# The first tile of a two-layer FFN kernel: halo transfers, split of the seven taps, and order of the first roundings changed

**Profile.** One profiled execution on the slowest core, in us unless ns is written; L12 is line 12 of the kernel. 1 busy time (PEld: TensorE's weight loads), 2 busy tenths in 40 slices (PEclk: granted clock), 3 DMA queues, 4 the chain that ended last, 5 costly groups with the idle time before them and its releaser, 6 DMA issues.

```text
span 1183.2 us, 27469 instructions
## 1 busy us (share of the span) xinstructions
PE 1160.4 (98%) x10102; PEld 1087.3 (92%) x10102; DVE 854.8 (72%) x1200; ACT 751.8 (64%) x1299; POOL 725.1 (61%) x554
## 2 busy tenths in 40 slices
PE   4999999999999999999999999999999999999998
PEld 3877899999999989989999998999999999898997
DVE  6779586886868779587795868868687695876443
ACT  4876665657566576666656666575665756666564
POOL 6787665565655656556565655656556565565554
PEclk9999999999999999999999999999999999999999
DMA  7321001000000001000010000100000010000000
GB/s 198 101 67 34 2 18 35 18 33 0 17 33 17 33 0 37 13 17 33 7 43 0 17 33 17 33 0 17 33 17 33 0 47 4 13 0 14 2 1 27
DMA packets 15694, 31.60 MB, mean 27 GB/s; under 512 B 1462, under 2 KB 9780, under 8 KB 15664
## 3 DMA queue, kind: packets, MB, share of 16 engines
q1 hardware_dynamic: 15664, 31.19, 8.2%
HBM read 24.89 MB, written 6.29 MB: 26 GB/s over the span
## 4 chain that ended last, share of the span: by engine, by line
PE 93%; POOL 3%; DVE 1%; ACT 1%; DMA 1%; SPq 1%; issue 0%; DVEq 0%; ACTq 0%
PE h L365 28%; PE acc L414 19%; PE h L382 15%; PE acc L395 12%; PE acc L424 10%; PE acc L404 7%; POOL g_lo L1113 2%; DMA stage_out<-in_moe_w_out 1%; POOL in_lo L1107 1%; PE acc L470 1%; PE acc L474 1%; ACT g_hi L686 0%; POOL out_lo L1107 0%; DVE g_full L952 0%; DVE pre L943 0%
## 5 line engine op out<-in xcount | busy, mean ns | idle before, releaser
L1113 POOL TENSOR_TENSOR g_lo<-g_full,g_hi 128x512 fp32r<-128x512 f32 x511 | 685.2, 1341 | 444.7 <-ACT g_hi L686 444.5
L686 ACT ACTIVATE g_hi<-g_full 128x512 fp32r<-128x512 f32 x512 | 322.6, 630 | 107.6 <-PE acc L424 99.9
L956 DVE SCALAR_TENSOR_TENSOR g_full<-pre,h 128x512 f32<-128x512 f32 x256 | 174.1, 680 | 137.2 <-ACT pre L673 137.1
L943 DVE TENSOR_SCALAR pre<-h 128x512 f32<-128x512 f32 x240 | 165.8, 691 | 143.1 <-PE h L382 142.0
L670 ACT ACTIVATE pre<-pre 128x512 f32<-128x512 f32 x240 | 151.9, 633 | 168.8 <-DVE pre L943 166.6
L673 ACT ACTIVATE pre<-h 128x512 f32<-128x512 f32 x256 | 153.5, 600 | 129.1 <-PE h L382 125.9
L365 PE MATMUL h<-feed_hi,in_lo 64*128 64x512 f32 x512 | 203.5, 398 | 2.5 <-DVE g_full L952 1.7
L382 PE MATMUL h<-feed_hi,in_lo 64*128 64x512 f32 x512 | 203.6, 398 | 0.0
L395 PE MATMUL acc<-g_lo,out_tail 64*128 64x512 f32 x508 | 200.0, 394 | 2.2 <-POOL g_lo L1113 2.2
L382 PE MATMUL h<-feed_tail,in_tail_hi 64*128 64x512 f32 x512 | 201.5, 394 | 0.0
L404 PE MATMUL acc<-g_lo,out_tail 64*128 64x512 f32 x508 | 201.5, 397 | 0.0
(11 more groups left out here) (128 smaller groups left out, 3276.6 us busy)
## 6 DMA issues: line engine op xcount, KB each, us to landing
x_tile<-in_x SPq DMA_DIRECT2D x14, 960.0 KB
result<-o_tile SPq DMA_DIRECT2D x16, 384.0 KB, 2.3
stage_out<-in_moe_w_out SPq DMA_DIRECT2D x8, 384.0 KB, 4.6
stage_in<-in_moe_w_in SPq DMA_DIRECT2D x8, 256.0 KB, 2.8
gen<-in_weight_gen SPq DMA_DIRECT2D x16, 112.0 KB, 2.2
stage_tail<-in_moe_w_in SPq DMA_DIRECT2D x16, 64.0 KB, 2.8
stage_tail<-in_moe_w_in SPq DMA_DIRECT2D x8, 128.0 KB, 3.8
x_tile<-in_x SPq DMA_DIRECT2D x1, 768.0 KB
```

The source lines that it names most:

```text
L686: nc.scalar.activation(g_hi[:, f % RING, :], g_full[:, f % RING, :], ACT.Copy).then_inc(hi_ready, 1)
L943: nc.vector.tensor_scalar(pre[:, f % RING, :], h_bank[f % RING][:, :], 0.0, None, ALU.min).then_inc(min_ready, 1)
L956: nc.vector.scalar_tensor_tensor(out=g_full[:, slot, :], in0=pre[:, slot, :], scalar=1.0, in1=h_bank[slot][:, :], op0=ALU.min, op1=ALU.mul ...
L1113: nc.gpsimd.tensor_tensor(g_lo[:, slot, :], g_full[:, slot, :], g_hi[:, slot, :].bitcast(F32), ALU.subtract).then_inc(lo_ready, 1)
```

**Timings so far.**

| | before |
|---|---|
| median of 3 runs, us | 1185.46 (1184.07 to 1186.27) |
| the profiled execution's own time, us | 1184.77 |
| its span, us | 1183.2 |
| PE busy | 1160.4 us, 98% of the span |
| DVE, ACT, POOL busy | 72%, 64%, 61% |
| the chain that ended last | PE 93%, POOL 3%, DVE 1%, ACT 1%, DMA 1% |
| PE busy in 100 to 1180 us | 1078.44 of 1080 us |

**Computes.**

```python
w = np.exp(weight_gen - max); w = w / (sum + 1e-9)          # [B, S, 8 heads, 7 taps]
out = np.einsum('bshk,bskhg->bshg', w, windows_of_7_rows(x))
h = x @ w_in;  g = np.where(h > 0, h, np.exp(np.minimum(h, 0)) - 1);  y = g @ w_out
h = y @ w_in2; g = h * np.clip(h + 3, 0, 6) / 6;                      z = g @ w_out2
```

**Patch.** The halo of tile 0 comes in four parts for each half of its rows (48 and 15 partitions for each sequence) instead of 63 partitions; the near three rows stay in SyncE's queue (SP), the far three are issued by ACT. POOL takes three of the seven taps instead of two: it multiplies taps 5 and 2, adds them, and multiplies tap 0, and DVE adds both results. DVE's first multiply reads the softmax weights from SBUF and no longer from their copy in PSUM. The four main blocks are transposed into a PSUM bank of their own with a signal of their own (first_turned); ACT rounds x of tile 0 ahead of chunk 1's weights, and DVE may make feed_lo after the first of ACT's four roundings. The output weights of a chunk have a semaphore of their own, so ACT's first two roundings of a chunk don't wait for them, and the first matmuls wait for one and for two low parts of chunk 0. The 22 warm-up transposes become 18 pairs of 64-column matmuls and 5 pairs of 512-column matmuls, issued after chunk 0's first rounding.

```diff
 SIXTH = 1.0 / 6.0
-WARM_FROM = 11
-WARM_TURNS = 22
-FIRST_TAPS = [6, 3, 2, 1, 0]
-FIRST_POOL_TAPS = [5, 4]
+WARM_COLD = 18
+WARM_WIDE = 5
+FIRST_TAPS = [6, 4, 3, 1]
+FIRST_POOL_TAPS = [5, 2, 0]
 TAP_ORDER = [(0, False), (1, False), (2, False), (1, True), (3, False), (2, True), (4, False), (3, True),
...
                      for i in range(2)]
+        pool_taps.append(pre[:, 0:2, :].rearrange("p s c -> p (s c)")[:, 0:tile_rows * d_model])
...
         turned_tail = [a[:, P + cols:P + cols + cols // 2] for a in acc]
+        turned_first = acc[0][:, 0:cols]
+        turned_tail_first = acc[0][:, cols:cols + cols // 2]
...
+        halo_parts = [(s + first, s + last) for s in starts for first, last in ((1, 49), (49, per_batch))]
         def x_loads(t):
             if isinstance(t, int) and t == 0:
-                return 16 * batch
-            return 16 * (2 * batch + 1) + 16 * (t - 1)
+                return 16 * len(halo_parts)
+            return 16 * (len(halo_parts) + batch + 1) + 16 * (t - 1)
...
                 sp.dma_start(stage_out[:, slot, :, :],
-                             w_out[layer][:, n * chunk_steps:(n + 1) * chunk_steps, :]).then_inc(done, 16)
+                             w_out[layer][:, n * chunk_steps:(n + 1) * chunk_steps, :]
+                             ).then_inc(stage_out_loaded[slot], 16)
...
                 if t:
-                    sp.wait_ge(tap_pool, 2)
+                    sp.wait_ge(tap_pool, 4)
                     sp.wait_ge(att, (t - 1) * ATT_OPS + ATT_X)
...
                              ).then_inc(x_loaded if t else x_own, 16)
-                near = 0 if t else FIRST_TAPS[1]
                 if not t:
-                    for s in starts:
-                        sp.dma_start(x_tile[s + 1:s + per_batch, near:ahead, :],
-                                     x_rows[s:s + per_batch - 1, rows - ahead + near:rows, :]).then_inc(x_near, 16)
+                    for first, last in halo_parts:
+                        sp.dma_start(x_tile[first:last, halo // 2:halo, :], x_rows[first - 1:last - 1, rows - halo // 2:rows, :]
+                                     ).then_inc(x_near, 16)
+                    return
                 for s in starts:
-                    sp.dma_start(x_tile[s + 1:s + per_batch, 0:near or ahead, :],
-                                 x_rows[s:s + per_batch - 1, rows - ahead:rows - ahead + (near or ahead), :]
-                                 ).then_inc(x_loaded, 16)
+                    sp.dma_start(x_tile[s + 1:s + per_batch, 0:ahead, :],
+                                 x_rows[s:s + per_batch - 1, rows - ahead:rows, :]).then_inc(x_loaded, 16)
...
                     pe.wait_ge(g_ready, 2 * c + f % 2 - 3)
+                if part == 4 and isinstance(c, int) and c == 0:
+                    pe.wait_ge(stage_lo, 2)
                 if f == 0 and part == 0:
...
                 if f == 0 and part == 3:
-                    pe.wait_ge(hi_done, hi_parts * t + hi_parts)
+                    pe.wait_ge(hi_done, hi_parts * t + hi_parts - 1)
                 weight, moving = [(in_lo, feed_hi), (in_hi, feed_hi), (in_hi, feed_lo), (in_tail_hi, feed_tail),
...
                 w = slice(at * P, (at + 1) * P)
-                lo_done, lo_parts = (x_ready, 3) if layer == 0 else (y_ready, 2)
+                hi_done, lo_done, lo_parts, hi_parts = ((x_hi_ready, x_ready, 3, 4) if layer == 0
+                                                        else (y_hi_ready, y_ready, 2, 3))
                 if part == 0:
...
                     pe.wait_ge(lo_done, lo_parts * t + lo_parts)
+                if f == 0 and part == 4:
+                    pe.wait_ge(hi_done, hi_parts * t + hi_parts)
                 weight, moving = [(in_lo, feed_hi), (in_hi, feed_hi), (in_hi, feed_lo), (in_tail_hi, feed_tail),
...
-                        pe.wait_ge(stage_lo, 4 * (chunk0 + f // chunk_steps) + 2)
+                        pe.wait_ge(stage_lo, 4 * (chunk0 + f // chunk_steps) + 2 if chunk0 + f else 1)
                     if f > 0:
...
+            def warm(half, bank, n, weight, moving):
+                return nc.tensor.matmul(bank[:, 0:n], weight[half], moving[half], start=True, stop=True)
+            def warm_wide(pairs):
+                for _ in range(pairs):
+                    warm(lower, acc_main[1], cols, in_hi[:, 0, 0:P], in_hi[:, 0, 0:cols])
+                    warm(upper, acc_tail[1], cols, in_hi[:, 0, 0:P], in_hi[:, 0, 0:cols])
...
             pe.wait_ge(id_ready, 1)
-            pe.wait_ge(att, WARM_FROM)
-            for _ in range(WARM_TURNS):
-                nc.tensor.transpose(acc_main[1][:, 0:P], identity[:, :], identity[:, :])
+            for _ in range(WARM_COLD):
+                warm(lower, acc_main[1], tail, identity[:, :], identity[:, 0:tail])
+                warm(upper, acc_tail[1], tail, identity[:, :], identity[:, 0:tail])
+            pe.wait_ge(stage_hi, 1)
+            warm_wide(WARM_WIDE)
             pe.wait_ge(att, ATT_OPS - 1)
-            turn_whole(x_block, 0, x_turned, (att, ATT_OPS))
+            for j in range(tile_rows):
+                turn = nc.tensor.transpose(turned_first[:, j * P:(j + 1) * P], x_block(j), identity[:, :])
+            turn.then_inc(first_turned, 1)
+            pe.wait_ge(att, ATT_OPS)
+            for j in range(2):
+                turn = nc.tensor.transpose(turned_tail_first[:, j * P:(j + 1) * P], x_block(tile_rows + j), identity[:, :])
+            turn.then_inc(x_turned, 2)
             phase(0, 0, 0, 1, 1, None, x_turns(1, 0), 0)
...
                 if n % 4 == 0:
-                    act.wait_ge(stage_loaded[c % 2], 80 * (c // 2 + 1))
+                    act.wait_ge(stage_loaded[c % 2], 64 * (c // 2 + 1))
+                if n % 4 == 2:
+                    act.wait_ge(stage_out_loaded[c % 2], 16 * (c // 2 + 1))
                 loaded, hi, _ = weight_part(n)
...
             def round_x(t, side, feed, part):
-                if part == 0:
+                first = isinstance(t, int) and t == 0
+                main, tails = (turned_first, turned_tail_first) if first else (turned[side], turned_tail[side])
+                if part == 0 and first:
+                    act.wait_ge(first_turned, 1)
+                elif part == 0 or part == 1 and first:
                     act.wait_ge(x_turned, 2 * (t + 1))
                 if part == 0:
-                    src, dst = turned[side], feed_hi[feed][:, :]
+                    src, dst = main, feed_hi[feed][:, :]
                 elif part == 3:
...
                     u = part - 1
-                    src = turned_tail[side][u * tail:(u + 1) * tail, :].rearrange("p (c k) -> p c k", c=2)
+                    src = tails[u * tail:(u + 1) * tail, :].rearrange("p (c k) -> p c k", c=2)
                     dst = even_odd(feed_tail[feed][0:tail, :], u)
...
+            for first, last in halo_parts:
+                nc.scalar.dma_start(x_tile[first:last, 0:halo // 2, :], x_rows[first - 1:last - 1, rows - halo:rows - halo // 2, :]
+                                    ).then_inc(x_loaded, 16)
             soften(0)
             move_soft(0, soft_first)
-            for n in range(8):
+            for n in range(4):
                 cut_weight(n)
...
                 round_x(0, 0, 1, part)
+            for n in range(4, 8):
+                cut_weight(n)
...
                                 by_row = tap[:, k % 2, :].rearrange("p (r d) -> p r d", d=d_model)
-                                if isinstance(t, int) and t == 0:
-                                    dve.wait_ge(tap_pool, 3)
-                                    by_row = pool_taps[0].rearrange("p (r d) -> p r d", d=d_model)
                                 ins = nc.vector.tensor_tensor(dst, rows_sum[:, :, f_], by_row[:, :, f_], ALU.add)
                         else:
-                            if isinstance(t, int) and t == 0 and 0 < k < 3:
-                                dve.wait_ge(*[(x_near, 16 * batch), (x_loaded, x_loads(0))][k - 1])
                             if k == 0:
                                 need(5)
-                                if isinstance(t, int) and t == 0:
-                                    dve.wait_ge(x_cleared, len(starts))
-                                if isinstance(t, int) and t < 2:
-                                    dve.wait_ge(soft_moved, t + 1)
-                                if isinstance(t, int) and t == 0:
-                                    dve.wait_ge(x_own, 16)
-                                else:
-                                    dve.wait_ge(x_loaded, x_loads(t))
+                                if isinstance(t, int) and t == 1:
+                                    dve.wait_ge(soft_moved, 2)
+                                dve.wait_ge(x_loaded, x_loads(t))
                             elif k > 2:
...
                             dst = total if k == 0 else tap[:, k % 2, :].rearrange("p (g e) -> p g e", e=group)
```

(67 more changed lines are left out.)

**Forecast.** PE is full from 100 us, so only the first 50 us count. Chunk 2's load caps the 3.1 us earlier PE begin; the chain gains 0.3 + 1.0 to 1.5 us, 1.2 to 1.9 saved: 1183.7 us, range 1181.6 to 1185.4.

**Outcome.** New time over old: 0.9985, so close to no change.

The changed kernel took 1183.68 us, the median of 22 runs (1182.98 to 1184.71), beside 1185.49 us (1184.07 to 1186.59, 22 runs) for the kernel before. The ratio is 0.9985 with a 95% interval of 0.9979 to 0.9992: 1.81 us faster, 0.15%.

A forecast was written before the change was run, and what follows sets the result against it.

The forecast's parts named there:

- Only a part of the head start would reach the end: First 50 us: of PE's 3.1 us earlier begin, most is not kept; 1.2 to 1.9 us saved.
- the head start: First layer: PE begins at about 15.5 us, 3.1 us earlier than the 18.60 us before.
- the forecast limit: Weight loading: chunk 2 may load only when POOL has cut chunk 0; about 1.5 us of PE's earlier begin is lost.
- the forecast sum: Whole kernel: 1.2 to 1.9 us saved, from a chain gain of 0.3 + 1.0 to 1.5 us.
- PE begins at 15.5 us, 3.1 us earlier: First layer: earlier last steps of the sum, and feeds no longer behind chunk 1's weights or the tails, advance PE 3.1 us.
- the sum's last steps: Tile 0's sum before PE begins: its last steps start near 14 us instead of 16.20.
- POOL's three products and the sum: Tile 0 on POOL: about 6.3 us from the near halo rows, expected at about 7 us.
- Chunk 2's load takes half of the head start: Near 23 us: chunk 2's load waits for POOL's cut of chunk 0; about 1.5 us becomes longer PE idling.
- the forecast gain of 0.3 us: Chunk 2's load: its issue goes from 17.55 to about 17.3 us, a 0.3 us part of the chain's gain.
- POOL's cut of chunk 0: The step that lets chunk 2 load: at about 13.4 us where it was at 13.6, hardly moved.
- Four transfers land about 1 us ahead of the fifth: ACT's rounding of chunk 2: waiting only for the transfers before the last one is about 1 us less.
- A longer idle stretch of PE near 23 us, and the low clock stays: About 1.5 us becomes longer PE idling; the clock of 0.50 at 30 to 32 us stays, perhaps a few us earlier.

The follow-up runs named there:

- the kernel with both edits: The changed kernel with 24 transposes of 128 columns as warm-up and chunk 2 loaded early to free buffers: 1181.84 us, ratio 0.9974.

**Why the prediction was right, and which steps of it missed.**

**The main cause.** The changed kernel is faster because the chain from step 0's activations through ACT's rounding of weight chunk 2 to POOL's first low part of g (g_lo) runs earlier, and most of that hangs on one part of the change: ACT no longer waits for the chunk's output weights ahead of its first rounding. With that wait put back the kernel took 1184.95 us (ratio 0.9999, interval 0.9990 to 1.0008): ACT stood 1.38 us for them, g_lo came 1.35 us later, and 1.27 of the 1.81 us were lost, median against median. That part alone is not the gain either: in the kernel before, the same separation alone gave 0.36 us (1184.63 against 1184.99, ratio 0.9995, interval 0.9986 to 1.0004). So by the medians it takes the separation and the earlier step 0 together. How much the earlier step 0 adds is not settled: about 1 us by the medians, but at most 0.2 us by the traces, where g_lo stands at 25.01 us with the separation alone and at 24.82 in the changed kernel (25.39 before).

**Only a part of the head start would reach the end: right in size.** The forecast was 1.2 to 1.9 us out of a head start of 3.1 us; the medians differ by 1.81 us and lie within 0.1 us of 1183.7. The closeness is luck in good part. The head start was half as long, something else than the forecast limit took it, and 1183.7 lay near the top of the forecast sum.

**PE begins at 15.5 us, 3.1 us earlier: wrong, the step was mis-sized by half.** It began at 17.14, 1.46 us earlier. Of the 1.64 us that were missing, 0.5 us lay ahead of the sum's last steps, which began at 14.50 and not 14. The near halo rows were in use at 7.7 us and not 7.0. So their transfers in four parts brought nothing: POOL used these rows at 6.56 to 7.98 us in three traces with the old halo transfers and at 7.35 to 7.94 us in five with the new ones. POOL's three products and the sum took 6.4 us (7.74 to 14.14), the 6.3 that was forecast. The other 1.14 us lay between the last steps and PE's first matmul: 2.64 us (14.50 to 17.14) where 1.5 us were forecast and 2.40 us stood before. In it the four transposes took 1.12 us where they took 0.66 before. Even with quick transposes the way is 2.18 us (14.36 to 16.54, in the kernel with both edits), so rounding x ahead of chunk 1's weights saves 0.2 us and not 0.9. The softmax began later, too: its first step on the vector engine, which waits for the logits' transfer, came at 3.61 instead of 2.83. ACT issued four halo transfers from 0.75 to 2.73 us and its table load ended only at 4.03, but its exponential waited for the vector engine until 4.45.

**Chunk 2's load takes half of the head start: the step that failed.** In the changed kernel's trace ACT did not wait for that load at all; it rounded chunk 2 at 23.12 right behind its exponential. TensorE's pace took the head start before the load could: 512-column matmuls every 0.43 us from 17.14 to 21.3, the level of 1.2 GHz, though the profile's granted-clock column has 1.00 there. The replaced warm-up is the cause: with 24 transposes of 128 columns in its place the pace was 0.23 us at once and the first activation came 1.51 us earlier. The idle gap of 1.3 us behind the new warm-up did not slow PE down, since the warm-up's own wide matmuls were already as slow (0.63 to 0.77 us each); whether its form or its timing kept the level low, no run told apart. But with the old warm-up ACT then waited 1.86 us for chunk 2 and the kernel took 1184.17 us (0.9992). So the load's limit was real and stood close behind, within 0.5 us of the rounding at 23.12. Its terms missed as well: its issue went from 17.55 to 18.03, not to 17.3, because POOL's cut of chunk 0 began at 14.14 and not at 13.4; the forecast gain of 0.3 us there was a loss of 0.5 us. With chunk 2 loaded early to free buffers alone the kernel took 1183.58 us, nothing gained; with the early load and the old warm-up together 1181.84 us (0.9974, interval 0.9963 to 0.9986). These two edits, each worth nothing alone, show both limits and what the head start is worth once it is let through.

The Trainium skill, in "TensorE: Matmul & The Clock Gate", part "What's actually happening", says that the array's default state is the throttled one and activity releases it. The transposes of the kernel before agree: each lasted 0.42 us at first and 0.27 us at the end of the 4.1 us that they took. The new warm-up had brought no such release by 13.95 us. That the granted-clock column shows 1.00 meanwhile comes from this case's traces.

**Four transfers land about 1 us ahead of the fifth: right in kind, in the changed kernel more.** By the times from issue to landing, chunk 2's fourth transfer landed 0.85 us ahead of the fifth in the kernel before (22.81 and 23.66) and 1.85 us ahead in the changed one (22.66 and 24.51). That is why the wait that was dropped would have cost 1.4 us in the changed kernel and cost only 0.25 us before.

**A longer idle stretch of PE near 23 us, and the low clock stays: half right.** PE did not idle longer, since it was slow: 0.72 us from 22 to 28 us, where it was 1.06 before. The low granted clock stood at 28.7 to 32 us in the changed kernel's trace (by 0.66 in 28 to 30 and 0.50 in 30 to 32), but three edits of it were traced with 1.00 there. In these traces the stretch costs little: from the first g_lo to the last rounding of tile 1 (feed_again) it was 30.98 us with it (24.82 to 55.80) and 30.68 us (24.66 to 55.34) in the kernel that only loads chunk 2 early. Where it was longer, from 26 to 33 us behind PE's idle stretch in the kernel with the old warm-up, it was 31.59 us (25.27 to 56.86), 0.9 us more.

**What stays open.** The traces of before and after differ by 0.57 us at g_lo and by 0.4 us in span, the medians by 1.81 us. The executions that were traced lie nearer to each other than the medians: the first of the kernel before took 1184.77 us (0.72 below its median of 1185.49), the changed kernel's 1184.32 us (0.64 above its median of 1183.68), so 0.45 us is between them and 1.36 us is in how the executions differ. The first trace of the kernel before waited 0.25 us for chunk 2, a second one, at 1184.68 us, not at all. What happens in its slower executions was not seen. The clock may have a part in them: of 44 other executions of the kernel before, the 11 with a mean granted clock of 0.997 took 1185.68 us on average, the 16 with 0.998 took 1184.90 and the 17 with 0.999 or more 1184.86 us. In the changed kernel's executions there is no such order (5 with 0.997: 1183.48 us; 2 with 0.998: 1184.51; 15 with 0.999 or more: 1183.70). So a part of the 1.81 us may come from where the lower clock falls; no run tested that.

**What to carry to other kernels.**

When a start-up stage is made faster, list every wait behind it that comes within the hoped gain, and test them by lifting each alone and all together: here two edits worth nothing each were worth 1.84 us together. Judge a warm-up by the pace of the first real matmuls (start to start against their column count), not by the profile's granted clock. Split a semaphore where a consumer needs only the first of several transfers; here most of the gain was lost without it, though alone it gave only 0.36 us. Trace a kernel more than once before a difference of a microsecond is explained by one pair of traces; here two traces of the same kernel began PE's first layer 0.96 us apart.

**What the runs showed of the hardware.**

- Warm-up of 18 pairs of 64-column and 5 pairs of 512-column matmuls, each on half of the array's rows, kept PE busy from 3.77 to 13.95 us with an idle gap of 1.3 us before the transposes; the matmuls behind it ran at 0.43 us per 512 columns until about 21.4 us, and the 512-column ones in it were as slow. After 22 or 24 transposes of 128 by 128 (4.1 to 5.3 us) and a gap of at most 0.4 us they ran at the quick pace, 0.23 us, from the start. The granted-clock column had 1.00 in both cases.
- The granted clock can also fall soon after such transposes: in the second trace of the kernel before it was 0.50 at 20 to 22 us, and matmuls followed each other every 0.43 us from 19.66 on.
- With halo transfers of 48 and 15 partitions and the far half issued by ACT, chunk 0's first four transfers were in use at 9.54 us; with 63 partitions, all issued by SyncE, and ACT waiting for the same four, at 11.73 us. The Trainium skill, in "DMA: Bandwidth & Descriptors", section "Why a DMA increments its semaphore by 16 and not by 1", says that a transfer is spread over the largest number of engines, up to 16, that divides the slowest dimension of its source and of its destination. By this rule it is, as an estimate, 9 engines for 63 partitions, and 16 and 15 for 48 and 15. The earlier landing of chunk 0 agrees, but no run here told the split from the second issuing engine, and the near halo rows themselves were in use no earlier (7.74 and 7.98 us in these two traces, 7.59 in the kernel before).
